# Splitting the first weight load, quartering the score matmuls and widening the warm-up matmuls in a retention and feed-forward kernel

## The edit

The first weight slot's load is split in two with a semaphore each: its w_in half stays where the slot was, its w_out half is issued behind chunk 4's q, k and v, and ScalarE rounds it after chunk 3's output is copied instead of after chunk 2's. The counts that later users of the staging buffers wait for are adjusted. From chunk 2 on, each score matmul (64 rows, 128 keys) becomes two of 64 keys each. The matmuls on zeros go from 10 and 5 of 128 columns to 5 and 3 of 256.

```diff
-WARM_UP = 10
-FILL = 5
+WARM_UP = 5
+FILL = 3
...
         def w_count(job):
-            return 16 * (job // 2 + 1)
+            return 16 * ((job + 1) // 2)
...
-            load_plain(0, 0)
+            sp.dma_start(staged(0)[:, 0:DM], weights_in[0, :, 0:DM]).then_inc(first_w_in_landed, 16)
             load_qk(4)
             load_kv(4)
+            sp.dma_start(staged(0)[:, DM:2 * DM], weights_in[0, :, DM:2 * DM]).then_inc(first_w_out_landed, 16)
             load_plain(0, 1)
...
-                act.wait_ge(w_landed[job % 2], w_count(job))
+                if job == 0:
+                    act.wait_ge(first_w_in_landed, 16)
+                else:
+                    act.wait_ge(w_landed[job % 2], w_count(job))
...
                 act.activation(in_slot(f)[0], staged(job)[:, 0:DM], ACT.Copy).then_inc(w_in_hi_ready, 1)
+                if job == 0:
+                    return
...
                 if g == FIRST - 2:
                     split_hi(0, 0)
+                if g == FIRST - 1:
+                    act.wait_ge(first_w_out_landed, 16)
+                    act.activation(out_slot(0)[0], staged(0)[:, DM:2 * DM], ACT.Copy).then_inc(w_hi_ready, 1)
...
+                parts = 2 if g >= 2 else 1
                 for a in range(PAIRS):
-                    for half in range(2):
-                        rows = slice(half * D, (half + 1) * D)
-                        mm = pe.matmul(scores(g)[half][:, a * C:(a + 1) * C], k_t(g)[rows, a, :],
-                                       q_t(g)[rows, a, :], start=True, stop=True)
-                        if a == PAIRS - 1:
-                            mm.then_inc(scores_done, 1)
+                    for part in range(parts):
+                        keys = slice(part * P // parts, (part + 1) * P // parts)
+                        for half in range(2):
+                            rows = slice(half * D, (half + 1) * D)
+                            mm = pe.matmul(scores(g)[half][keys, a * C:(a + 1) * C], k_t(g)[rows, a, keys],
+                                           q_t(g)[rows, a, :], start=True, stop=True)
+                            if a == PAIRS - 1 and part == parts - 1:
+                                mm.then_inc(scores_done, 1)
...
-            zeros = state[0][:, 0:2, :].rearrange("p a d -> p (a d)")
+            zeros = state[0][:, :, :].rearrange("p a d -> p (a d)")
...
-                    pe.matmul(psum[:, 6, 0:2 * D], zeros, zeros, start=True, stop=True)
+                    pe.matmul(psum[:, 6, 0:PAIRS * D], zeros[:, 0:P], zeros, start=True, stop=True)
```

More of the change, by code:

```diff
@@ L218, in retention_ffn_kernel @@
         ring_landed = [[sem(f"{x}_landed{i}") for x in ("q", "k", "kv")] for i in range(2)]
+        first_w_in_landed = sem("first_w_in_landed")
+        first_w_out_landed = sem("first_w_out_landed")
         w_landed = [sem(f"w_landed{i}") for i in range(2)]
```

## The computation

```python
def _attn_ref(q, k, v):
    for t in range(S):
        state = gamma[None, :, None, None] * state + np.einsum('bhd,bhe->bhde', k[:, :, t], v[:, :, t])
        y[:, :, t] = scale * np.einsum('bhd,bhde->bhe', q[:, :, t], state)
    return y

def _moe_ref(x, w_in, w_out):
    h = x @ w_in
    g = np.maximum(h, 0.0) + np.log1p(np.exp(-np.abs(h)))
    return g @ w_out

def _moe2_ref(x, w_in, w_out):
    h = x @ w_in
    g = h * np.clip(h + 3.0, 0.0, 6.0) / 6.0
    return g @ w_out

x = attn_out.transpose(0, 2, 1, 3).reshape(1536, 512)
return _moe2_ref(_moe_ref(x, w_in, w_out), w_in2, w_out2)
```

## The kernel as it stood

| | |
|---|---|
| median of 3 runs | 554.12 us (553.94 to 555.58) |
| profiled execution, its own time | 553.88 us |
| its span | 552.0 us |
| TensorE matmuls busy | 546.7 us (99%) |
| VectorE / ScalarE / GpSimd busy | 396.8 / 276.7 / 179.7 us |
| share of the chain that ended last: PE / DMA / SPq | 95% / 2% / 1% |
| score matmuls (line 911), busy, all chunks | 9.3 + 5.1 us |
| matmuls on zeros: before the scores of chunk 0 / after them | 4.64 / 1.38 us |

### One profiled run, no edit

The page is one execution under the profiler, slowest core; times in us unless marked ns, Lnnn a source line. Parts: engine busy times, 40 slices in busy tenths (PEclk is TensorE's granted clock), DMA queues, the critical chain, the costliest instruction groups (busy, mean ns, idle before and its releaser), DMA issues.

```text
span 552.0 us, 7885 instructions
## 1 busy us (share of the span) xinstructions
PE 546.7 (99%) x2942; PEld 450.4 (82%) x2942; DVE 396.8 (72%) x605; ACT 276.7 (50%) x455; POOL 179.7 (33%) x207
## 2 busy tenths in 40 slices
PE   8999999999999999999999999999999999999997
PEld 8877777888888888888888888888888888888886
DVE  3785765887978777768666666778788888877653
ACT  1565453776877787766223332544534444434211
POOL 2633210027765566600000000007666777600000
PEclk9999999999999999999999999999999999999999
DMA  8864542223121211222334222232224212221522
GB/s 311 317 229 157 193 151 65 88 77 112 62 73 61 75 62 55 77 77 76 91 100 151 79 89 102 79 113 79 76 75 153 65 52 75 76 78 54 176 76 77
DMA packets 24902, 58.46 MB, mean 106 GB/s; under 512 B 2080, under 2 KB 2080, under 8 KB 24864
## 3 DMA queue, kind: packets, MB, share of 16 engines
q1 hardware_dynamic: 24864, 57.95, 31.7%
HBM read 54.79 MB, written 3.15 MB: 105 GB/s over the span
## 4 chain that ended last, share of the span: by engine, by line
PE 95%; DMA 2%; SPq 1%; POOL 0%; issue 0%; ACT 0%
PE psum L968 31%; PE psum L969 30%; PE psum L970 30%; DMA kv<-kv_in 2%; PE psum L911 1%; PE psum L962 1%; SPq L346 1%; PE psum L929 1%; PE psum L949 1%; SPq L352 0%; POOL k_dec L442 0%; SPq L355 0%; ACT g_c L598 0%; SPq L363 0%
## 5 line engine op out<-in xcount | busy, mean ns | idle before, releaser
L968 PE MATMUL psum<-g_hi,w_out 128*128 128x512 f32 x384 | 150.1, 391 | 0.0
L969 PE MATMUL psum<-g_lo,w_out 128*128 128x512 f32 x384 | 149.4, 389 | 0.0
L970 PE MATMUL psum<-g_hi,w_out 128*128 128x512 f32 x384 | 149.4, 389 | 0.0
L797 DVE TENSOR_TENSOR sums_h<-psum,sums_h 128x512 f32<-128x512 f32 x96 | 64.5, 686 | 44.4 <-PE psum L970 44.4
L458 POOL TENSOR_TENSOR sums<-stage 128x256 f32<-128x256 f32 x16 | 15.3, 957 | 240.1 <-DMA stage<-weights_in 240.1
L968 PE MATMUL psum<-form_hi,w_in 128*128 128x512 f32 x224 | 87.1, 389 | 0.0
L969 PE MATMUL psum<-form_lo,w_in 128*128 128x512 f32 x224 | 87.1, 389 | 0.0
L970 PE MATMUL psum<-form_hi,w_in 128*128 128x512 f32 x224 | 87.1, 389 | 0.0
L968 PEld LDWEIGHTS psum<-g_hi,w_out 128*128 128x128 f32 x384 | 72.1, 188 | 15.9 <-issue 1.2
L970 PEld LDWEIGHTS psum<-g_hi,w_out 128*128 128x128 f32 x384 | 72.1, 188 | 15.1
L969 PEld LDWEIGHTS psum<-g_lo,w_out 128*128 128x128 f32 x384 | 72.1, 188 | 14.7
(11 more groups left out here) (99 smaller groups left out, 784.7 us busy)
## 6 DMA issues: line engine op xcount, KB each, us to landing
stage<-weights_in SPq DMA_DIRECT2D x80, 512.0 KB, 3.8
qk<-qk_in SPq DMA_DIRECT2D x16, 256.0 KB, 3.7
kv<-kv_in SPq DMA_DIRECT2D x6, 512.0 KB, 3.5
qk_lead<-qk_in SPq DMA_DIRECT2D x8, 256.0 KB, 6.8
kv_lead<-kv_in SPq DMA_DIRECT2D x4, 512.0 KB, 7.4
out_t<-raw_b SPq DMA_DIRECT2D x8, 256.0 KB, 4.6
out_t<-g_c SPq DMA_DIRECT2D x4, 256.0 KB, 2.1
table<-table_in SPq DMA_DIRECT2D x1, 518.0 KB, 5.1
```

What stands on the lines that cost most here:

```text
L797: dve.tensor_tensor(to, a, b, op).then_inc(combined, 1)
L968: pe.matmul(to, w[0], x[0], start=start, stop=False)
L969: pe.matmul(to, w[0], x[1], start=False, stop=False)
L970: return pe.matmul(to, w[1], x[0], start=False, stop=stop)
```

## On the chip

The edit hardly moved the run time (+0.33%).

The changed kernel takes 556.53 us (median of 8 runs, 555.66 to 556.87), against 554.19 us for the kernel before in the same comparison (8 runs, 553.93 to 555.58): 1.0033 times as long, 95% interval 1.0024 to 1.0043. The profiled execution of it took 556.84 us.

A forecast was written before the change was run, and what follows sets the result against it. The prediction took TensorE to bound the whole span, busy 546.7 of 552.0 us, with a wait on the path only in the lead-in. It summed 554.12 - 0.4 (load) - 0.45 (scores) + 0.05 = 553.3 us, range 552.0 to 554.4.

The forecast's parts named there:

- the sum: Whole kernel: 554.12 us, less 0.4 for the earlier load, less 0.45 for quartered scores, plus 0.05, giving 553.3 us.
- The load: Lead-in, chunk 4's k and v: 256 KB less ahead lands them 0.65 us earlier, of which TensorE gains 0.4 us.
- The scores: Score matmuls on quarters: 1.04 instead of 1.09 us per chunk, chunks 5 to 11 fully, 2 to 4 partly, about 0.45 us.
- The wider zeros: Lead-in matmuls on zeros: warm-up streams the same columns, fill 0.28 us more on 1.38, mostly vanishing before the load wait.
- The way to a slower kernel that was named: Scores bound by matmul number: 0.04 us for each of 32 passes, ten chunks lose 1.9 us, 555.6 us; slower: chance 0.07.

## Review

### Why the prediction was wrong

The prediction gave 553.3 us (552.0 to 554.4), with a chance of 0.07 for slower by over 0.3%; the kernel took 556.53 us, 1.0033 times the time before.

The step that failed is the sum, 554.12 - 0.4 - 0.45 + 0.05 us. It counted the columns and groups of the matmuls and had no term for getting the instructions to TensorE; that was left at nothing, without a reason.

The main cause: in the lead-in, the stretch ahead of the first matmul with w_in, TensorE ran out of instructions, twice, for 1.29 and 1.70 us. They come in blocks of 256, in packets of 16 KB; the pauses stand 256 instructions apart, inside runs of matmuls without a wait, and a packet landed 1.45 and 1.37 us before each ended. Together that is 2.99 us, where the first matmul with w_in started 3.18 us later in the profiled executions (27.35 against 24.17 us) and the medians differ by 2.3 us. Two smaller differences nearly cancel: chunk 1's output started 0.51 us later (12.73 against 12.22 us), ahead of both pauses and for a reason that the runs don't tell, and the idle time of 0.47 us ahead of chunk 4's state read went.

It takes two parts of the change together. Cutting each score matmul of chunks 2 to 4 in two adds 32 loads and matmuls per chunk to a stretch that has few wide matmuls: with them TensorE ran through the 256 instructions between the pauses in 4.7 us (8.0 us for the same count in the kernel before, 17.7 to 25.7 us), while from its entering a block to its use of the following one 6.6 us went by (19.45 to 26.03 us); the difference, 1.9 us, is the second pause with its edges. The wider zeros take 28 instructions from the front, and the block for the first pause came later: its packet started at 16.87 to 17.26 us in the three kernels with 28 instructions fewer there and at 14.49 to 15.21 us in the five others. With the score matmuls of chunks 2 to 4 left whole the kernel took 0.9995 times the time before; with the cut score matmuls alone 1.0009; with these and the split load, but the old zeros, 1.0009; with the split load and the wider zeros but whole score matmuls 0.9998; with the whole change and 28 empty instructions put back behind the zeros 0.9994 (0.9985 to 1.0004), and there the first pause was gone.

Point by point:

- The load: it was to land 0.65 us earlier, and 0.4 us of that was counted as gained, out of 0.47 us for which TensorE idled before chunk 4's state read. The decayed keys of chunk 4 started 0.59 us earlier (20.99 against 21.58 us), which agrees. The gain is not shown: that idle time ended with ScalarE's copy of the decayed q (done at 21.84 us, the state read following at 21.94) and not with the decayed keys, and in the changed kernel the first pause held up the scores ahead of the state read until 23.52 us. Without the cut score matmuls, the split load and the wider zeros together took 0.9998 times the time before (0.9988 to 1.0009), which neither shows a gain of 0.4 us nor excludes it.
- The scores: cutting them was to save 0.05 us per chunk, 0.45 us in all. From chunk 5 on it was 0.05 to 0.06, but the run of wide matmuls behind them gave most of it back. The first lines of both timelines from chunk 5's scores to its state read, before and after:

```profile
29.84 1.16 PE L911 MATMUL psum<-qk 64*128 64x128 f32 x16
30.93 0.50 PE L968 MATMUL psum<-x_hi,w_in 128*128 128x512 f32 x1
...
33.88 0.32 PE L949 MATMUL psum<-q_dec,state 64*64 64x128 f32 x1
```

```profile
33.05 1.10 PE L928 MATMUL psum<-qk 64*64 64x128 f32 x32
34.09 0.50 PE L985 MATMUL psum<-x_hi,w_in 128*128 128x512 f32 x1
...
37.07 0.32 PE L966 MATMUL psum<-q_dec,state 64*64 64x128 f32 x1
```

  The scores go from 1.09 to 1.04 us, the wide run from 2.95 to 2.98: 0.02 us per chunk is left, which agrees with the 0.12 us that the whole remainder of the kernel gained over seven chunks (527.70 against 527.82 us).
- The wider zeros: they were counted as the same columns and 0.28 us of fill, most of it hidden. Without the cut score matmuls that holds within the interval (0.9998 together with the split load); left out were the 28 instructions fewer ahead of chunk 1, which put off the block that the first pause waited for.
- The way to a slower kernel that was named was passes bound by their number, at 0.04 us each and 555.6 us. It has the right quantity, the number of instructions, but the wrong place. Each of the 32 passes took 1.03 / 32 = 0.032 us; the stop came at the block, not at the pass.

What stays open: what exactly sets off the request for a block. In the kernels with wider zeros and nothing put back, the packet started 4.8 to 4.9 us after the 194th record (256 before the one that the first pause held up), in the others 2.9 to 3.5 us, though that record stood at nearly the same times (11.0 to 12.4 us). Whether the split load adds to the loss is open too, since no run had the cut score matmuls and the wider zeros without it. Nor was it tried whether the block comes sooner with less data in flight; the transfers were as dense in both kernels (406 and 397 GB/s from 15 to 20 us).

### What to carry to other kernels

In a stretch of many small matmuls, count instructions as well as columns: replacing one matmul by two on smaller parts of the array doubles the loads and matmuls that TensorE must be supplied with. Here that cost time where TensorE went through 256 of them in 4.7 us, and nothing that could be measured from chunk 5 on, where wide matmuls stand between (0.9995 times the time before with the whole change but the cut only there). A pause that the chain puts down to issue, inside a run of matmuls without a wait, is to be checked against the packets of the instruction queue and the count of instructions before it; "issue" alone says little, since the timeline also puts it on a wait for another engine's copy (the 0.47 us here). If two such pauses are a block apart, adding or removing instructions that do nothing, ahead of them, tests it.

### What the runs showed of the hardware

TensorE's instructions come in packets of 16 KB, one for 256 instructions: 24 packets before, 25 after, with pauses after 449 and 705 records and, in the three other kernels with cut score matmuls in chunks 2 to 4, after 705. A block was in use 1.2 to 1.6 us after its packet had landed, in the five pauses where TensorE was waiting for it, and each of the first two packets of a kernel took 1.0 to 1.1 us. From entering one block to using the following one 5.7 to 7.4 us passed where TensorE paused between them. Instructions without work are not free of effect: 28 of them, put ahead of chunk 1, brought the changed kernel from 1.0033 to 0.9994 times the time before, about 2 us.
